# First keys on ScalarE's queue, a later wait for the constants, and eight idle matmuls instead of twelve

## What was changed

The first cut of the keys is issued by ScalarE, ahead of the masks and the constants, where SyncE issued it behind the first queries. TensorE waits for the masks and constants at the transposes of the first tile, where it did so ahead of the first scores. The idle matmuls ahead of the first tile go from 12 to 8. VectorE's wait for the masks and constants stays where it was.

```diff
-WARM = 12
+WARM = 8
...
                 sp.dma_start(q_sb[0][0][:, :, 0:QCUT], q_loc[0, :, :, 0:QCUT]).then_inc(s_first, 16)
-                sp.dma_start(k_sb[0][0][:, :, 0:kc], k_loc[0, :, :, 0:kc]).then_inc(s_first, 16)
                 sp.dma_start(q_sb[0][0][:, :, QCUT:SEQ], q_loc[0, :, :, QCUT:SEQ]).then_inc(s_qk[0][0], 16)
...
+            first_keys = QCUT + STRIDE
+            nc.scalar.dma_start(k_sb[0][0][:, :, 0:first_keys], k_loc[0, :, :, 0:first_keys]).then_inc(s_first, 16)
             nc.scalar.dma_start(masks_sb[:], masks).then_inc(s_const, 16)
             nc.scalar.dma_start(consts[:], eye).then_inc(s_const, 16)
...
                 pe.wait_ge(s_probs, g + 1)
                 if g:
                     pe.wait_ge(s_pt_sb, g)
+                else:
+                    pe.wait_ge(s_const, 32)
...
             keep_warm(WARM)
             pe.wait_ge(s_prep, 4)
-            pe.wait_ge(s_const, 32)
```

## What the kernel has to compute

```python
scores = scale * np.matmul(q, k.transpose(0, 1, 3, 2))
mask_local = (rel >= 0) & (rel < stride)
mask_strided = (rel >= 0) & (pos[None, :] % stride == pos[:, None] % stride)
scores = np.where(masks[None, :, :, :], scores, -1000000000.0)
scores = scores - np.max(scores, axis=-1, keepdims=True)
attn = np.exp(scores)
attn = attn / (np.sum(attn, axis=-1, keepdims=True) + 1e-09)
return np.matmul(attn, v).astype(np.float32)
...
u = x + (x.transpose(0, 2, 1) @ U @ V).transpose(0, 2, 1)
return (u + np.maximum(u @ w_ch1, 0.0) @ w_ch2).astype(np.float32)
...
u = x + np.real(np.fft.fft(np.fft.fft(x, axis=1), axis=2))
un = (u - np.mean(u, axis=-1, keepdims=True)) / np.sqrt(var + 1e-06)
return (u + np.maximum(un @ w_ch1, 0.0) @ w_ch2).astype(np.float32)
```

## The kernel as it stood

| | before |
|---|---|
| profiled execution, us | 988.54 |
| its span, us | 986.7 |
| PE (TensorE) busy, us (share) | 980.9 (99%) |
| DVE (VectorE) busy, us (share) | 420.5 (43%) |
| ACT (ScalarE) busy, us (share) | 304.4 (31%) |
| PE in the chain that ended last | 99% |

### Profiler output for the unedited kernel

How to read it: one execution, slowest core, us unless ns; L and a number is a source line. 1 busy time by engine, 2 the same in 40 slices (tenths; PEclk the granted TensorE clock), 3 DMA queues, 4 the chain that set the end, 5 groups by cost and what they waited for, 6 DMA issues and landing times.

```text
span 986.7 us, 14726 instructions
## 1 busy us (share of the span) xinstructions
PE 980.9 (99%) x5676; PEld 876.8 (89%) x5677; DVE 420.5 (43%) x1206; ACT 304.4 (31%) x724; POOL 75.0 (8%) x102
## 2 busy tenths in 40 slices
PE   9999999999999999999999999999999999999998
PEld 6787899989989999999999999999999999999997
DVE  5888752222224333536638636635223522221221
ACT  6888641221123222222324422313212311111110
POOL 0011000000000000303303204211000000000000
PEclk9999999999999999999999999999999999999999
DMA  9960032202306511421607604432234412211200
GB/s 263 272 172 13 2 107 80 80 1 80 123 1 203 172 64 34 144 95 50 235 1 229 235 1 130 128 96 96 81 139 135 145 40 96 97 36 61 96 33 32
DMA packets 67222, 101.15 MB, mean 103 GB/s; under 512 B 27185, under 2 KB 34833, under 8 KB 67154
## 3 DMA queue, kind: packets, MB, share of 16 engines
q1 hardware_dynamic: 63666, 90.46, 28.7%
q0 software_dynamic: 3200, 9.45, 3.3%
q10 hardware_dynamic: 288, 0.31, 0.1%
HBM read 67.17 MB, written 33.03 MB: 102 GB/s over the span
## 4 chain that ended last, share of the span: by engine, by line
PE 99%; DVE 0%; issue 0%; DVEq 0%
PE pair_bank L1186 14%; PE pair_bank L1188 14%; PE pair_bank L1187 14%; PE bank L1209 14%; PE bank L1210 14%; PE bank L1208 13%; PE bank L1081 3%; PE pair_bank L1059 3%; PE bank L1254 2%; PE bank L1069 2%; PE bank L1271 1%; PE bank L1107 1%; PE bank L1282 1%; PE bank L1091 1%; PE bank L1294 1%; PE bank L1223 1%
## 5 line engine op out<-in xcount | busy, mean ns | idle before, releaser
L820 DVE SCALAR_TENSOR_TENSOR hl<-pair_bank,hh 128x384 fp32r<-128x384 f32 x192 | 106.9, 557 | 515.5 <-ACT hh L567 515.5
L567 ACT ACTIVATE hh<-pair_bank 128x384 fp32r<-128x384 f32 x192 | 94.4, 491 | 617.2 <-PE pair_bank L1188 617.2
L1186 PE MATMUL pair_bank<-uh,w1h 128*128 128x384 f32 x768 | 260.1, 339 | 0.0
L1188 PE MATMUL pair_bank<-uh,w1l 128*128 128x384 f32 x768 | 259.0, 337 | 0.0
L1187 PE MATMUL pair_bank<-ul,w1h 128*128 128x384 f32 x768 | 258.0, 336 | 0.0
L1210 PE MATMUL bank<-w2h,hl 128*128 128x512 f32 x576 | 227.5, 395 | 0.0
L1209 PE MATMUL bank<-w2l,hh 128*128 128x512 f32 x576 | 227.1, 394 | 0.0
L1208 PE MATMUL bank<-w2h,hh 128*128 128x512 f32 x576 | 226.5, 393 | 0.0
L1186 PEld LDWEIGHTS pair_bank<-uh,w1h 128*128 128x128 f32 x768 | 144.3, 188 | 7.9 <-issue 0.8
L1187 PEld LDWEIGHTS pair_bank<-ul,w1h 128*128 128x128 f32 x768 | 144.3, 188 | 6.9
L1188 PEld LDWEIGHTS pair_bank<-uh,w1l 128*128 128x128 f32 x768 | 144.1, 188 | 0.0
(11 more groups left out here) (108 smaller groups left out, 781.5 us busy)
## 6 DMA issues: line engine op xcount, KB each, us to landing
wraw<-w SPq DMA_DIRECT2D x64, 256.0 KB, 3.6
half<-res SPq DMA_DIRECT2D x36, 256.0 KB, 2.1
res<-half SPq DMA_DIRECT2D x12, 768.0 KB, 6.0
u_in<-un_t SPq DMA_DIRECT2D x12, 768.0 KB, 4.8
u_t<-acts SPq DMA_DIRECT2D x4, 1152.0 KB, 5.0
u_in<-u_t SPq DMA_DIRECT2D x6, 768.0 KB, 5.8
mixed<-res SPq DMA_DIRECT2D x18, 256.0 KB, 2.1
x<-mixed POOLq DMA_DIRECT2D x24, 192.0 KB, 4.9
```

The costliest lines, as they stand in the source:

```text
L567: nc.scalar.activation(hh[:, s % 2, :], hid_bank[s % 2][:, 0:GT], ACT.Relu).then_inc(s_hh, 1)
L820: nc.vector.scalar_tensor_tensor(hl[:, s % 2, :], hid_bank[s % 2][:, 0:GT], 0.0, hh[:, s % 2, :].bitcast(f32), ALU.max, ALU.subtract).then ...
L1186: mm(dst, w1h[:, f, c, :], uh[i][:, c, :], start=(c == 0), stop=False)
L1188: ins = mm(dst, w1l[:, f, c, :], uh[i][:, c, :], start=False, stop=(c == CT - 1))
```

## On the chip

The edit hardly moved the run time (+0.15%).

The changed kernel took 990.26 us, the median of 14 runs (987.48 to 992.15), beside 988.23 for 14 runs of the kernel before (987.51 to 988.67). The ratio is 1.0015, with a 95% interval of 1.0008 to 1.0022: a little slower. The profiled execution took 990.20 us with a span of 988.4.

A forecast was written before the change was run, and what follows sets the result against it. TensorE was taken to set the kernel's length, with the change acting in its first 8 us. The earlier start and the clock term gave 988.2 - 1.3 + 0.2 = 987.1 us, range 986.2 to 988.5.

The forecast's parts named there:

- The first scores were to start near 4.9: TensorE's start: eight idle matmuls end at about 4.7, keys land by about 4.8, so scores start 1.5 us earlier.
- The constants were estimated to land at 5.7 to 6.3: ScalarE's queue: masks and constants, now behind 224 KB of keys, land at 5.7 to 6.3 instead of 4.25.
- VectorE to mask from 6.1 to 6.5: VectorE's first mask, which waits for masks and constants, starts 1.2 to 1.5 us ahead of 7.66.
- A shift of the first tiles was to reach the end: Behind the first masking: one chain of full engines, so the earlier start carries to the end, 1.3 us off 988.2.
- The clock was given 0.2 us: TensorE's first scores: earlier ones run partly at the lower pace of 1.2 GHz, which adds 0.2 us.
- The strongest way to a slower end: First three tiles: fewer idle matmuls delay the clock; idle matmuls cost 2 us, scores 1; about 989.9; slower by over 0.2%: 0.07.

## Looking back

### Why the prediction was wrong

The prediction was 987.1 us, 1.1 us faster, and the kernel took 990.26, outside its range of 986.2 to 988.5. The main cause of the outcome is an idle stretch of TensorE, made by two parts of the change together, and the fall of its clock behind it. The keys, put ahead of the masks and constants on ScalarE's queue, made the constants land at 7.84 us instead of 4.25; VectorE's first mask, which waits for them, came no earlier (7.82 against 7.66), so the scores' lead of 1.7 us became 2.1 us of idle TensorE behind the first tile, and after it the clock was granted at half (0.51, 1.2 GHz) for 3.5 us. With VectorE waiting for the masks alone the kernel took 987.43 us; with the waits as they are but the gap filled by eight more idle matmuls (matmuls on a tile of zeros) it took 988.91; with the change whole but for the twelve idle matmuls ahead of the first tile, 988.44. The eight idle matmuls alone, in the kernel before, took 988.02. So it takes both, the late constants and the early end of TensorE's first work.

1. The first scores were to start near 4.9, 1.5 us earlier. Right: they started at 4.72. The eight idle matmuls ended at 4.79, and the keys, first on ScalarE's queue, had landed at 4.55.

2. The constants were estimated to land at 5.7 to 6.3, and VectorE to mask from 6.1 to 6.5, 1.2 to 1.5 us earlier than before. This is the step that failed. That the first mask waits for the constants was named, but their landing was mis-sized by 1.5 to 2.1 us: they landed at 7.84, so that masking gained nothing. Two terms were too small. Their issue came at 2.34, 1.19 us later than before, since the keys' issue took 0.65 us and the masks' 0.87. And their time in flight rose from 3.1 to 5.5 us, because they now moved deeper in the time when SyncE's large loads of queries, keys and values were under way. Between 5.0 and 7.5 us the queues of the changed kernel had these shares of the 16 transfer engines (q1 is SyncE's, q10 ScalarE's; packets, MB, share):

```profile
q1 hardware_dynamic: 771, 0.53, 72.3%
q10 hardware_dynamic: 246, 0.25, 28.9%
```

With SyncE's loads behind the first queries held back until the constants were there, the constants landed 3.1 us after the same issue. The Trainium skill, in "DMA: Bandwidth & Descriptors", section "Queues, rings and completion order", says that each transfer engine takes turns between the queues, packet by packet. The trace agrees that both queues are served in the same stretch, with 0.53 MB moved for one beside 0.25 MB for the other.

3. A shift of the first tiles was to reach the end. That held, and worked the other way: the fourth tile's scores started 1.61 us late, and the span was 1.7 us longer. With VectorE waiting for the masks alone, masking started at 6.59 instead of 7.66, the fourth tile's scores 1.06 us earlier (11.03 against 12.09), and the span was 1.0 us shorter (985.7 against 986.7). The median was 987.43, with the kernel before measured again at 988.13, a ratio whose interval (0.9986 to 1.0004) still holds 1.

4. The clock was given 0.2 us, for a start at the lower pace. The higher pace came in time: the four idle matmuls behind the first scores took 1.04 us, as before. What was missed, and so put at nothing, is that the clock can fall again behind a gap. By itself the late mask put the second scores back by 0.16 us, which would have stayed inside the range; the scores and idle matmuls at half the clock added 1.45 us by the fourth tile. The strongest way to a slower end that the prediction named came to 989.9, near the time measured, but by another mechanism: a clock that comes up some tiles late because there are too few idle matmuls. That the size fits is luck. The mechanism exists: in the profiled run of the kernel before with eight idle matmuls, 990.58 us, the keys landed at 6.36 and the lower pace lasted until the third scores at 12.36. But the median of that kernel is 988.02, a ratio of 1.0003 (0.9994 to 1.0011), and in the trace of the changed kernel the clock had come up before it fell.

5. How the 2.0 us between the medians divide is known only roughly. Filling the gap leaves 988.91, which makes the clock worth 990.26 - 988.91 = 1.35 us and the later masking 0.7; but the constants landed later in that trace (8.43), and the filling may cost something itself. In the profiled run of the changed kernel the parts were 0.16 and 1.45 us. Its 14 runs give the clock still more: five had a mean clock of 0.999 or 1.000 and a median of 988.00 us (987.48 to 989.00), nine had 0.997 or 0.998 and a median of 990.42 (990.09 to 992.15). So a run that kept the clock lost nothing, and one that did not lost 2.4 us more. A mean of 0.998 over 988 us is about what 3 to 5 us at half the clock make, an estimate from these two numbers, beside the 3.5 us in the trace.

What stays open: each kernel has one trace, so why some runs of one kernel keep the clock and others lose it (nine of 14 here; two of 11 with twelve idle matmuls) was not seen. Two things differ between the traces of kernels that issue the constants alike, at 2.33 or 2.34: where these land (7.84 here, 8.43 with the gap filled, 8.6 with twelve idle matmuls), and when TensorE comes up to its higher pace; which of them decides was not tried.

### What to carry to other kernels

Before something is moved to another queue, follow what it pushes back to the first instruction that waits for it, on every engine: here TensorE's wait for the constants was moved out of the way and VectorE's was not. A transfer's time in flight read from one trace holds only for the traffic beside it: 112 KB took 3.1 us in the kernel before, 5.5 us when issued 1.2 us later beside the same large loads, and 3.1 us again when those loads were held back. And a lead that the next engine cannot use turns into idle time, which on TensorE can cost more than the lead was worth; idle matmuls belong where the wait is, and the wait had moved behind the first tile: filled there, none of 11 runs lost the clock, while with twelve ahead of the first tile two of 11 did. Of all versions the one that does not wait had the lowest median: the first mask needs the masks and not the constants, and with a semaphore of their own for the masks the kernel took 987.43 us.

### What the runs showed of the hardware

- An idle stretch of 2.1 us on TensorE was followed by 3.5 us at a granted clock of 0.51 (1.2 GHz); one of 2.78 us by 3.4 us at 0.52, which began about a microsecond after the work had resumed; one of 1.84 us, with SyncE's loads held back, by 0.50 from 11.8 to 18 us, beginning some 1.7 us after the work had resumed. Stretches of 0.39 and 0.62 us left it at 1.00. Each is one trace.
- The granted clock's column could not be trusted ahead of the first rise. With the keys third on ScalarE's queue it said 1.00 from the start, while the first eight scores took 1.17 us and four idle matmuls 1.89; behind the rise they took 0.68 and 1.04. The pace of known matmuls is the surer sign.
- The moment at which TensorE comes up differs between executions: twelve idle matmuls that began at 1.19 took 5.30 us in the profile of the kernel before and 4.09 in that of the changed kernel with twelve. The Trainium skill, in "TensorE: Matmul & The Clock Gate", section "What's actually happening", says that the number of matmuls at the lower clock varies from run to run of one kernel. These two traces fit that, though they are of two kernels that differ in their loads; no kernel here has two traces.
- Beside SyncE's loads the third transfer on ScalarE's queue landed late whatever it was: 112 KB of constants at 7.84 to 8.64 us in four traces, 224 KB of keys at 7.86. With the loads held back the constants landed at 5.44 from the same place.
